# Linear attention ahead of two expert layers: key sums in plain fp32 with one head in each half of the array's columns

### What is the reference?

```python
# q, k, v: 8 batches x 8 heads x 576 tokens x 64; w_phi: 64 x 128
def phi(x):
    proj = np.einsum('bhsd,df->bhsf', x, w_phi)
    proj = proj - np.max(np.abs(proj), axis=-1, keepdims=True)
    return np.concatenate([np.exp(proj), np.exp(-proj)], axis=-1)
q_p, k_p = (phi(q), phi(k))
kv = np.einsum('bhsf,bhsd->bhfd', k_p, v)      # 256 x 64 for each head
z = np.sum(k_p, axis=2)                        # 256 for each head
num = np.einsum('bhsf,bhfd->bhsd', q_p, kv)
den = np.einsum('bhsf,bhf->bhs', q_p, z)[..., None] + 1e-06
attn = num / den
# then two expert layers on x = attn as 4608 tokens x 512, top-1 of 8 experts:
# out[token] = gate * (relu(x @ w1[e]) @ w2[e]), w1: 8 x 512 x 1024, w2: 8 x 1024 x 512
```

### What was edited?

- `gather_kv` uses the unrounded exponentials `kp` and the values as loaded, in plain fp32: head 0 goes to output columns 0 to 63 of the array, head 1 to columns 64 to 127, ten matmuls of 256 moving columns a pair (the shared tile is the last chunk). The first two chunks are put ahead of the transposes of the queries, the others behind them.
- The column of ones goes. VectorE adds the four chunks of `kp` of each head to one (`sum_keys`, behind its shift of the queries), and TensorE multiplies that and the shared tile with ones, in eight matmuls of 128 moving columns, each 32 array columns wide (`sum_of_keys`).
- `spread_kv` takes both heads at once: four matmuls of 144 columns where there were eight of 73, and one for the feature sums.
- ScalarE writes each key exponential once, and evicts the sums in one piece of 128 x 384 where there were two of 65 x 256. GpSimd splits nothing any more. `kh`, `kl`, `vh`, `vl` go; an unused tile of the room they had keeps what follows apart.
- Some register loads are written with one call (`value_load`) where there were a load and a copy.

```diff
@@ -187,14 +188,13 @@
             mk = sb("mk", [P, 8], c=a)
             mq = sb("mq", [P, 8], c=a)
             mt = sb("mt", [P, 2], c=a)
-            kp = sb("kp", [P, 9, 2 * FEAT], c=a)
-            kh = sb("kh", [P, 9, 2 * FEAT], f32r, c=a)
-            kl = sb("kl", [P, 9, 2 * FEAT], f32r, c=a)
-            vh = sb("vh", [P, 9, VP], f32r, c=a)
-            vl = sb("vl", [P, 9, DH], f32r, c=a)
-            kvt = sb("kvt", [VW, 4 * FEAT], c=a)
+            kp = sb("kp", [P, 2, CT, 2 * FEAT], c=a)
+            kp2 = sb("kp2", [P, 2, 2, 2 * FEAT], c=a)
+            kp1 = sb("kp1", [P, 2, 2 * FEAT], c=a)
+            sb("apart", [P, ROOM], c=a)
+            kvt = sb("kvt", [P, 3 * FEAT], c=a)
             kvs = sb("kvs", [P, 2, 2, NW], c=a)
-            msel = sb("msel", [VW, H, XW], c=a)
+            msel = sb("msel", [P, PPB, 2, GW], c=a)
             lgp = [sb(f"lgp{n}", [P, CT, H, E], c=a) for n in range(2)]
             rden = sb("rden", [P, 2, 2, CT], c=a)
             posr = sb("posr", [P, CT, E], c=a)
...
@@ -344,20 +344,20 @@
                 r = i % 3
                 if i >= 3:
                     eng.wait_ge(s_tq, i - 2)
-                    eng.wait_ge(s_vs, i - 2)
-                for src, dst, w in ((k, ks, DH), (q, qs, DH), (v, vs, VW)):
+                    eng.wait_ge(s_kv, i - 2)
+                for src, dst in ((k, ks), (q, qs), (v, vs)):
                     s_ = src[b, h:h + 2]
                     main = s_[:, 0:MAIN * P, :].rearrange("h (p c) d -> p h c d", p=P)
-                    order = "p (c h) d -> p h c d" if w == DH else "p (h c) d -> p h c d"
+                    order = "p (h c) d -> p h c d" if dst is vs else "p (c h) d -> p h c d"
                     d_ = dst[r][:, 0:8, :].rearrange(order, h=2)
                     done = s_load[r] if i or dst is vs else s_k0 if dst is ks else s_q0
                     for h_ in range(2):
-                        eng.dma_start(d_[:, h_, :, 0:DH], main[:, h_]).then_inc(done, 16)
+                        eng.dma_start(d_[:, h_, :, :], main[:, h_]).then_inc(done, 16)
                     if i == 0 and dst is qs:
                         for half in range(2):
                             eng.dma_start(wphi[half * DH:(half + 1) * DH, :], w_phi).then_inc(s_wphi, 16)
                 for src, dst in ((k, ks), (q, qs), (v, vs)) if i else ((v, vs),):
-                    tail = vs[r][:, 8, 0:DH] if dst is vs else tl[r][:, 0 if dst is ks else 1, :]
+                    tail = vs[r][:, 8, :] if dst is vs else tl[r][:, 0 if dst is ks else 1, :]
                     for t in range(2):
                         eng.dma_start(tail[t * TAIL:(t + 1) * TAIL, :], src[b, h + t, MAIN * P:S, :]
                                       ).then_inc(s_load[r], 16)
...
@@ -456,17 +452,6 @@
                 eng.wait_ge(s_first[i], 16)
                 eng.dma_start(wts[:, 0, 0, i * PIECE:(i + 1) * PIECE], raw[:, i, :]).then_inc(s_high[i], 16)
 
-            def split_v(i):
-
-                r = i % 3
-                eng.wait_ge(s_load[r], loaded(i))
-                if i:
-                    eng.wait_ge(s_kv, 2 * i)
-                eng.tensor_copy(vh[:, :, 0:VW], vs[r][:, :, :]).then_inc(s_vh, 1)
-                eng.wait_ge(s_vh, i + 1)
-                eng.tensor_tensor(vl[:, :, :], vs[r][:, :, 0:DH], vh[:, :, 0:DH].bitcast(f32), ALU.subtract
-                                  ).then_inc(s_vs, 1)
-
             psteps = 0
 
             def step(ins):
...
@@ -764,19 +739,18 @@
                 eng.activation(xq[:, :], p_t[:, :], ACT.Copy)
                 eng.activation(xtt[:, :], p_pr[:, 0:P], ACT.Copy).then_inc(s_xq, 1)
 
-            def exp_k(i, h, dst, sign):
+            def exp_k(i, h, sign):
 
                 part, ready = ((slice(0, MAIN), s_dk), (slice(MAIN, 9), s_dt))[h]
-                done = s_kh if dst is kh else s_kexp
-                if dst is kh and sign == 1:
+                if sign == 1:
                     eng.wait_ge(ready, i + 1)
                     if i:
-                        eng.wait_ge(s_kl, 2 * i)
-                        eng.wait_ge(s_kls, i)
+                        eng.wait_ge(s_z, i)
                 half = slice(0, FEAT) if sign == 1 else slice(FEAT, 2 * FEAT)
-                last = eng.activation(dst[:, part, half], dk[:, part, :], ACT.Exp, scale=float(sign))
+                last = eng.activation(kp[:, :, :, :].rearrange("p h c f -> p (h c) f")[:, part, half], dk[:, part, :],
+                                      ACT.Exp, scale=float(sign))
                 if sign == -1:
-                    last.then_inc(done, 1)
+                    last.then_inc(s_kexp, 1)
 
             def exp_q(i):
                 eng.wait_ge(s_c, i + 1)
...
@@ -814,24 +792,20 @@
                 if i < 3:
                     router_loads((0, 2, 1)[i])
                 if i:
-                    for h in range(2):
-                        evict_kvt(i - 1, h)
+                    evict_kvt(i - 1)
                 if i < PAIRS:
-                    exp_k(i, 0, kh, 1)
+                    exp_k(i, 0, 1)
                 if i:
                     evict_kvs(i - 1)
                 if i + 1 < PAIRS:
                     evict_xk(i + 1)
                 if i < PAIRS:
-                    exp_k(i, 0, kh, -1)
-                    exp_k(i, 0, kp, 1)
-                    exp_k(i, 0, kp, -1)
+                    exp_k(i, 0, -1)
                 if i % PPB == 2 and i > PPB:
                     route_exp(i // PPB - 1)
                 if i < PAIRS:
-                    for dst in (kh, kp):
-                        for sign in (1, -1):
-                            exp_k(i, 1, dst, sign)
+                    for sign in (1, -1):
+                        exp_k(i, 1, sign)
                 if i + 1 < PAIRS:
                     evict_xq(i + 1)
                 if i == 0:
...
@@ -986,11 +959,13 @@
                 shift(dk[:, 5 * h:5 * h + MAIN, :], tiles_of(p_pr, 8)[:, MAIN * h:MAIN * (h + 1), :],
                       mk[:, MAIN * h:MAIN * (h + 1)]).then_inc(s_dk if h == 0 else s_dk1, 1)
 
-            def low_k(i, h):
-                part = slice(5 * h, 5 * h + MAIN)
-                eng.wait_ge(s_kexp, 2 * i + h + 1)
-                eng.tensor_tensor(kl[:, part, :], kp[:, part, :], kh[:, part, :].bitcast(f32), ALU.subtract
-                                  ).then_inc(s_kl, 1)
+            def sum_keys(i):
+
+                eng.wait_ge(s_kexp, 2 * i + 2)
+                if i:
+                    eng.wait_ge(s_z, i)
+                step(eng.tensor_tensor(kp2[:, :, :, :], kp[:, :, 0:2, :], kp[:, :, 2:4, :], ALU.add))
+                eng.tensor_tensor(kp1[:, :, :], kp2[:, :, 0, :], kp2[:, :, 1, :], ALU.add).then_inc(s_ksum, 1)
 
             def shift_tails(i):
                 nonlocal maxes
...
@@ -1138,7 +1113,7 @@
                     shift_tails(i)
                     largest_q(i)
                     shift_q(i)
-                    low_k(i, 0)
+                    sum_keys(i)
                 else:
                     for n in range(PPS - 1):
                         low_set(n)
...
@@ -1149,8 +1124,6 @@
                     read_ranks(i // PPB - 1)
                 if i == PPB * PICK + 2:
                     pick_first(0)
-                if i < PAIRS:
-                    low_k(i, 1)
                 if i:
                     divide(i - 1)
                 if i % PPB == 3 and i > PPB:
...
@@ -1576,56 +1548,52 @@
                     last = eng.transpose(p_c[:, t * P:(t + 1) * P], dq[:, t, :], ident)
                 last.then_inc(s_c, 1)
 
-            def gather_kv(i, h):
-
-                dst = (p_k, p_t)[h][0:VW, 0:2 * FEAT]
-                first = 2 * i + h + 1
-                if h == 0:
-                    eng.wait_ge(s_vs, i + 1)
+            def gather_kv(i, chunks):
+
+                r = i % 3
+                if chunks[0] == 0:
+                    eng.wait_ge(s_load[r], loaded(i))
                     if i:
                         eng.wait_ge(s_kvs, i)
-                    else:
-                        eng.wait_ge(s_set, 1)
-                elif i + 1 < PAIRS:
-                    eng.wait_ge(s_xq, i + 2)
-                eng.wait_ge(s_kh, first)
-
-                def tiles(m, v_, k_):
-                    for c in range(MAIN):
-                        eng.matmul(dst[0:v_.shape[2], :], v_[:, 4 * h + c, :], k_[:, 5 * h + c, :],
-                                   start=m == 0 and c == 0, stop=False)
-
-                tiles(0, vh[:, :, 0:VW], kh)
-                tiles(1, vl, kh)
-                eng.wait_ge(s_kl, first)
-                tiles(2, vh[:, :, 0:VW], kl)
-
-            def shared_tile(i):
-
-                dst = [bank[0:VW, 0:2 * FEAT] for bank in (p_k, p_t)]
-                for m, (v_, k_) in enumerate(((vh[:, :, 0:VW], kh), (vl, kh), (vh[:, :, 0:VW], kl))):
-                    if m == 2:
-                        eng.wait_ge(s_kls, i + 1)
-                    for g in range(2):
```

(107 more changed lines are left out.)

### What did one profiled run look like?

How to read it: one execution, slowest core, us unless ns; L and a number is a source line. 1 busy time by engine, 2 the same in 40 slices (tenths; PEclk the granted TensorE clock), 3 DMA queues, 4 the chain that set the end, 5 groups by cost and what they waited for, 6 DMA issues and landing times. The chain is left out here.

```text
span 1451.3 us, 35060 instructions
## 1 busy us (share of the span) xinstructions
PE 1413.2 (97%) x10894; PEld 1221.0 (84%) x10894; DVE 773.6 (53%) x1412; ACT 588.8 (41%) x1026; POOL 525.0 (36%) x573
## 2 busy tenths in 40 slices
PE   7999999999899999999999999789999999999997
PEld 6999999999788888888888888678888888888886
DVE  4888888898965233244533234656223454344352
ACT  5788887888423221232421222413112233223231
POOL 3445554555641332332432333443223233232222
PEclk9999999999999999999999999889999999999999
DMA  5544444458344111223322112443211442242211
GB/s 131 120 110 107 100 111 111 106 120 227 106 168 152 45 37 38 45 89 88 111 87 38 45 38 65 126 146 115 90 45 35 161 160 95 100 156 102 95 37 42
DMA packets 180854, 141.65 MB, mean 98 GB/s; under 512 B 131131, under 2 KB 149947, under 8 KB 180160
## 3 DMA queue, kind: packets, MB, share of 16 engines
q1 hardware_dynamic: 156976, 92.43, 22.0%
q0 software_dynamic: 19936, 46.42, 10.8%
q10 hardware_dynamic: 3760, 0.33, 0.2%
HBM read 105.92 MB, written 32.67 MB: 95 GB/s over the span
## 5 line engine op out<-in xcount | busy, mean ns | idle before, releaser
L1748 PE MATMUL bank<-wts,hh 128*128 (+1 forms) x1280 | 327.3, 398 | 1.1 <-ACT hh L872 0.9
L1748 PEld LDWEIGHTS bank<-wts,hh 128*128 128x128 f32 x1280 | 235.7, 189 | 47.7 <-issue 1.6
L872 ACT ACTIVATE hh<-bank 128x512 fp32r<-128x512 f32 x160 | 87.0, 595 | 445.4 <-PE bank L1778 445.4
L1731 PE MATMUL bank<-wts,xh 128*128 (+1 forms) x640 | 257.6, 402 | 9.7 <-issue 5.4
L1733 PE MATMUL bank<-wts,xl 128*128 (+1 forms) x640 | 251.3, 393 | 0.0
L1732 PE MATMUL bank<-wts,xh 128*128 (+1 forms) x640 | 250.6, 392 | 0.0
L1364 DVE TENSOR_SCALAR ys<-bank,pair 128x512 f32<-128x512 f32 x80 | 60.0, 750 | 284.6 <-PE bank L1748 284.6
L1748 PE MATMUL bank<-wts,hl 128*128 (+1 forms) x640 | 172.6, 392 | 0.0
L655 POOL DMA_INDIRECT x_tokens<-ys,pair x43 | 43.8, 1019 | 326.1 <-DVE ys L1364 312.2
L1354 DVE TENSOR_SCALAR hid<-bank 128x512 f32<-128x512 f32 x80 | 55.1, 689 | 193.9 <-PE bank L1733 193.3
L655 POOL DMA_INDIRECT out<-ys,pair x40 | 40.7, 1016 | 312.0 <-DVE ys L1364 292.0
(11 more groups left out here) (289 smaller groups left out, 2366.5 us busy)
## 6 DMA issues: line engine op xcount, KB each, us to landing
raw<-in_moe_w SPq DMA_DIRECT2D x52, 1024.0 KB, 6.4
ks<-in_k SPq DMA_DIRECT2D x64, 128.0 KB, 3.0
qs<-in_q SPq DMA_DIRECT2D x64, 128.0 KB, 3.6
vs<-in_v SPq DMA_DIRECT2D x64, 128.0 KB
x_tokens<-xo SPq DMA_DIRECT2D x32, 256.0 KB, 4.2
wts<-raw POOLq DMA_DIRECT2D x4, 1024.0 KB, 7.9
xin<-x_tokens,pair POOLq DMA_INDIRECT x86, 4.4
bins<-pair,idx POOLq DMA_INDIRECT x83, 3.9
```

The costliest lines, as they stand in the source:

```text
L872: eng.activation(hh[:, half * 4:half * 4 + 4, :].rearrange("p a n -> p (a n)"), src[:, :], ACT.Copy).then_inc(s_hh, 1)
L1731: eng.matmul(dst[:, :], xh[:, c, :], wh, start=c == 0, stop=False)
L1748: last = eng.matmul(b_y[:, :], h_[:, c, :], wts[:, bass.ds(p_, 1), s_, at:at + D], start=c + m + s_ == 0, stop=c + m == FC)
```

### How fast was the old version?

| what | before |
|---|---|
| time, median of 3 runs (lowest to highest) | 1453.41 us (1452.45 to 1454.04) |
| span of the profiled execution | 1451.3 us |
| TensorE busy, over the span | 1413.2 us (97%) |
| VectorE, ScalarE, GpSimd busy, over the span | 773.6, 588.8, 525.0 us |
| attention stage, from the first key transpose to the last numerator | about 5 to 380 us |
| TensorE's granted clock, 40 to 450 us | 1.00 of full speed |
| VectorE `kl` for one head (four chunks) | 1230 ns, twice a pair |
| ScalarE `kh` and `kp` | 677 and 674 ns each, four of each a pair |
| GpSimd `vh`, `vl`, `kl` | 680, 1319, 1373 ns, once a pair |

### Did it help?

The edit cost 1.9% of the run time.

The changed kernel took 1481.41 us (median; 1476.31 to 1483.86) where the kernel before took 1453.31 us: a ratio of 1.0186, with a 95% interval of 1.0165 to 1.0207. It is slower by 28 us. The profiled execution of the changed kernel has a span of 1474.5 us beside 1451.3 us before. It is the fastest of its four repeats, so the two traces show 23 of the 28 us.

The account below looks back on a forecast made before the run. TensorE was taken to bound the attention stage; 3.44 us removed less 2.88 us added saves 0.56 to 0.6 us a pair, 18 to 19 us in all, giving 1436 us, range 1424 to 1448 us.

Parts of the forecast that it names:

- What bounds the kernel: Attention stage: TensorE shows no idle time in 100 us, so a saving there of its time should reach the end.
- The work removed: Each pair of heads: three-product key sums, 2.99 us, and shared tile, 0.45 us, go; together 3.44 us.
- The work added: Each pair: ten fp32 key-sum matmuls of 256 columns, 2.28 us, and eight feature-sum matmuls, 0.6 us.
- the net sum: Each pair: 3.44 less 2.88 us saves 0.56 to 0.6 us, 18 to 19 us in all.
- The spread, called even: Each pair's spread: half as many but wider matmuls and a small extra one come out about even.
- The place of the early chunks: Two key-sum chunks ahead of the shifted queries' transposes should keep the wait for the shift from showing.
- The other engines keep up: Attention stage: VectorE swaps two 1.23 us subtractions for additions of about 1.2 and 0.7; ScalarE loses four of eight key exponentials.
- The register loads: Expert stage: should stay as it is; the changed register loads were put at nothing.
- The way to slower that was named: Column-half fp32 matmuls don't overlap: key sums 4.5 us, feature sums 1 us, kernel near 1520 us; slower overall given 0.07.

Follow-up runs that it names:

- the last step: Feature sums moved right behind the key sums, against the variant with unsplit key sums, padded shared tile and feature sums in one shape: 1460.1 us, a pair 11.27 us.

### Why was the prediction wrong?

The forecast was 1436 us, with a range of 1424 to 1448 us; the changed kernel took 1481.4 us where the kernel before took 1453.3.

**The main cause.** The change makes TensorE use its array in other shapes one after another: 12 changes of shape a pair of heads where there were 5. Where a run took one away or added one, it was worth 0.09 to 0.15 us (0.06 in the last step, which uncovered a wait for VectorE), and in the trace a weight load in the new shape mostly starts late, with nothing named that it waits for. With the same matmul columns and five of the seven new changes taken out (key sums in one run, the shared tile padded to the full rows, the feature sums in one shape and right behind the key sums), the kernel took 1460.1 us in place of 1481.4. Putting the key sums in one run, which only moves two chunks of them, by itself brought a pair from 11.91 to 11.61 us. In the kernel before, three tiny matmuls a pair cost 19.3 us more when they used half of the array's columns than when they used all, like the transposes round them.

**What bounds the kernel: right.** The forecast said that TensorE bounds the attention stage and that a change in its work there reaches the end. It did, with the other sign: 0.71 us a pair, 22.2 us in the stage, and 1 us in the rest. Two things stand beside it. The numerator waits for ScalarE's eviction of the spread in every pair of both kernels, 0.17 us before and 0.24 after. And of the 22.2 us about 3 are waits in two rounds near the end of the stage, which a shorter start and tail make good.

**The work removed: right.** The old key sums and shared tile, 3.44 us a pair, went.

**The work added: right by column, wrong as a sum.** The forecast priced ten fp32 matmuls of 256 columns in column halves at 0.89 ns a column, 2.28 us. Brought into one uninterrupted run of one shape they took 2.31 us. As the change orders them they took 2.61 us, and the feature sums 0.71 us where 0.6 was forecast. In the fastest variant, with seven changes of shape a pair, the two took 2.31 and 0.57 us, which is the 2.88 us of the forecast; so its prices were right for blocks that aren't broken up.

**The step that failed: the net sum, 2.88 us of new work against 3.44, a saving of 0.56 us or more a pair.** It added up blocks and left out the borders between them, without a reason. The sums themselves came to 3.32 us in place of 2.88. The transposes beside the split key sums grew from 0.85 to 1.02 us, the key projection from 0.91 to 1.09, the projections behind the feature sums from 1.30 to 1.41, the transposes of tail and queries from 0.71 to 0.81: 0.56 us a pair in blocks whose instructions hadn't changed and that have a new neighbour of another shape. The transposes of keys grew by 0.05, which is the longer wait for ScalarE behind them. The spread, called even, came to 0.89 us in place of 0.66, since its small extra matmul takes 0.25 us of its own. Together: 0.12 us less in the sums, 0.61 more in the other blocks, 0.23 more in the spread, or 0.72 us (0.71 with the rounding).

The Trainium skill bears on this step: "TensorEngine Tiling (Array Packing)", Key Properties, says that changing the tiling mode, and not merely the tile, drains TensorE. The runs agree with it for fp32 in so far as a change of shape cost 0.09 to 0.15 us in them; that the cost is a drain they don't show. Some rows of the kernel before don't fit so simply: there the products with 64 weight columns in fp32r stand between products with 65 and keep the pace, 0.47 us for four:

```profile
259.35 0.63 PE L1595 MATMUL p_k<-kh,vl 128*64 128x256 f32 x4
...
259.82 0.63 PE L1595 MATMUL p_k<-kl,vh 128*65 128x256 f32 x4
...
260.29 0.63 PE L1595 MATMUL p_t<-kh,vh 128*65 128x256 f32 x4
```

Whether fp32r is free of it wasn't tried.

**The place of the early chunks: wrong.** The forecast held that two chunks of the key sums ahead of the transposes of the shifted queries keep a wait for VectorE from showing. There was no wait to hide: with all chunks behind those transposes the kernel took 1470.7 us, 10.7 less than as changed. The split only added two changes of shape. Such a wait, up to 0.2 us a pair, appeared in the steady rounds only in the fastest of the variants.

**The other engines keep up: right.** VectorE's busy time fell from 87.27 to 78.33 us in 100, ScalarE's from 81.72 to 57.73. The relief was real, and no time came of it.

**The register loads: nothing speaks against it.** The experts' stretch took 1068.2 us before and 1069.3 after, and 1069.4 in the old kernel with the new loads and three small matmuls a pair in its attention stage. Other traces of the stretch with these loads read 1071.1 to 1071.8 us, so a difference of 1 us is less than it varies by.

**The way to slower that was named: not the one.** It was that fp32 products on halves of the columns don't overlap, with 4.5 us for the key sums. They took 2.31 us in one run and 2.61 as ordered. The result is slower by another way.

**What stays open.** The repeats of the changed kernel lie between 1476.3 and 1483.9 us, wider than the others; the trace is of the fastest, so 5 of the 28 us are not traced. Two more changes of shape than before remain in the best variant, and were not taken out; its pairs take 11.27 us where the kernel before has 11.20. Most of the 6 us by which it is still slower isn't in these pairs: in one round near the end of the attention stage TensorE waits 3.7 us for the load of the last pair's values and then has about half the clock for 3 us (16.41 us for the round, where the kernel before takes 11.32). The changed kernel waits 1.46 us at that place; why the load comes late wasn't tried. Nor was it separated how the cost of a change of shape splits between draining and an uncovered weight load.

### What carries over to other kernels?

When TensorE is the limit, count the borders as well as the blocks: write down the rows and columns of the array that each product of the loop uses, and count how often that shape changes in one round. Here each fp32 change cost 0.09 to 0.15 us, as much as 100 to 165 moving columns in column halves at 0.90 ns (an estimate). Put products of one shape next to each other; and it can pay to pad a product with zeros to its neighbours' shape, as the shared tile did (0.15 us a pair less for the same columns). When the steady round has come right, read the last rounds too: there a late load cost as much as several changes of shape. A change that unloads engines that nobody waits for has to pay on the engine that is waited for.

### What did the runs show of the hardware?

- Two fp32 products on halves of the array's columns, with different moving data of 128 rows each, keep the pace of products on row halves: 2560 columns in 2.31 us, 0.90 ns a column, against 0.89.
- At eight of the twelve changes of shape in a pair the next weight load starts 0.17 to 0.39 us after the last one ended, with "issue" as its releaser; at a ninth ScalarE is named, and at three no gap shows. The time lost is visible only from start to start: TensorE's busy share read 99.94%, though 12 changes at 0.09 to 0.15 us are, as an estimate, 1.1 to 1.8 us of a pair's 11.91.
- A 4-column fp32 matmul of the same shape among transposes costs 0.17 us (four transposes take 0.61 us with it between them and 0.44 us without, 0.11 us each), and one with full weights behind the spread 0.25 us, a change of shape included. Small products are not free either.
- With all chunks of the key sums in one run, TensorE stood idle for 3.77 us near the end of the attention stage; from 370.1 to 373.5 us, right behind that wait, the granted clock was 0.56, and a numerator took 4.15 us in place of 2.73. Behind the changed kernel's wait of 1.46 us the clock stayed at 1.00, and the numerator took 2.73 us.
